# Attention: transposes and scores on halves of the array's rows, and the product of half a unit in one piece

### Which function is being tuned?

```python
def _attn_ref(q, k, v, w1, b1, w2):
    scores = scale * np.matmul(q, k.transpose(0, 1, 3, 2))
    ...
    scores = scores + bias.transpose(2, 0, 1)[None, :, :, :]
    scores = scores - np.max(scores, axis=-1, keepdims=True)
    attn = np.exp(scores)
    attn = attn / (np.sum(attn, axis=-1, keepdims=True) + 1e-09)
    return np.matmul(attn, v)
```

### What was edited?

Transposes of a full tile were nine of 128 rows each, the first head's four ahead of the scores and the other five behind them. Now they are 18 of 64 rows, alternating between lower and upper rows of the array, all behind the scores and behind one wait for both heads' normalization; the lower rows' results go to one PSUM bank (copied by ACT), the upper rows' to another (copied by DVE). Tile 0's scores were two matmuls over 128 rows into one buffer with one DVE instruction; now they are four over 64 rows into both buffers, with two DVE instructions on 64 partitions each. The product of half a unit is one piece, in the steps i = 0 and i = 2 of the next unit. ACT does its exponentials ahead of the copy in each step.

```diff
-    PRODUCT = {4: (0, 0, 0, 2), 0: (1, 0, 2, 5), 1: (1, 1, 0, 2), 2: (1, 1, 2, 4), 3: (1, 1, 4, 5)}
+    PRODUCT = {0: 0, 2: 1}
...
+                r, n = own(i, a), row(i, a)
                 nc.vector.tensor_tensor_reduce(
-                    out=probs(i, a).rearrange("p (c j) -> p c j", c=2),
-                    in0=score[a][:, :, 0:HALF],
+                    out=probs(i, a)[r].rearrange("p (c j) -> p c j", c=2),
+                    in0=score[a][r, :, 0:HALF],
...
-                        for a in heads(later(u, i, LEAD)[1]):
+                        for a in range(2):
                             bias_and_min(*later(u, i, LEAD), a)
-                    take_b(u, i)
+                    take_upper(u, i)
...
                 for i in range(TILES):
-                    take_a(u, i)
                     if u and i == 1:
                         take_out(u - 1, 0)
                     if u and i == 4:
                         take_out(u - 1, 1)
                     if later(u, i, 2):
                         exps(*later(u, i, 2))
+                    take_lower(u, i)
...
+            def turn_tile(u, i):
+                pe.wait_ge(normed, count(u, i, heads(i)[-1]))
+                wait(pe, taken_lower, step(u, i))
+                wait(pe, taken_upper, step(u, i))
                 if i == 1:
                     wait(pe, taken_r, u)
...
+                    one(turn[0], 0, both, at[0], 0)
+                    one(turn_r, edge + REM, both, FULL * P, 1).then_inc(turned_r, 1)
+                    for n in range(1, 2 * FULL):
+                        one(turn[0], REM * n, both, at[n], 0)
+                        one(turn[1], REM * (n - 1), both, at[n - 1], 1)
+                    pe.wait_ge(turned_r, FULL * u + i)
+                    one(turn_r, edge, both, FULL * P, 0)
+                    last = one(turn[1], REM * (2 * FULL - 1), both, at[-1], 1)
+                last.then_inc(turned, 1)
...
+                    for a in range(2):
+                        rows = slice(D * a, D * a + D)
+                        queries = q_rem[e][rows] if i == 0 else q[e][rows, P * (i - 1):P * i]
+                        last = nc.tensor.matmul(score[a][:, half, 0:HALF], queries, k[e][rows, cols], start=True, stop=True)
...
             for u in range(UNITS):
                 for i in range(TILES):
-                    if i:
-                        turn_first(u, i)
-                    else:
-                        turn_rem(u)
                     if later(u, i, LEAD):
                         scores(*later(u, i, LEAD))
-                    if i:
-                        turn_second(u, i)
-                    back, half, k0, k1 = PRODUCT[i]
-                    if u - back >= 0:
-                        product(u - back, half, k0, k1)
-            for i in range(TILES - 1):
-                _, half, k0, k1 = PRODUCT[i]
-                product(LAST, half, k0, k1)
+                    turn_tile(u, i)
+                    if i in PRODUCT and u:
+                        product(u - 1, PRODUCT[i], 0, STEPS)
+            for half in range(2):
+                product(LAST, half, 0, STEPS)
```

More of the change, by code:

```diff
@@ L399, in attention @@
     HEADS = 2 * FULL + 1
-    BLOCKS = 2 * FULL + 1
     WIDE = S + REM
@@ L418, in attention @@
         rinv = sb("rinv", [P, HEADS])
-        turned_p = [sb(f"pt{e}", [P, BLOCKS, WIDE]) for e in range(2)]
+        turned_p = [sb(f"pt{e}", [P, 2, STEPS, WIDE]) for e in range(2)]
         xo = [given.carried.b[:, S * e:S * e + S] for e in range(2)]
         score = [ps(f"score{a}", [P, 2, 512]) for a in range(2)]
-        turn_a = ps("turn_a", [P, 512])
-        turn_b = ps("turn_b", [P, 512])
+        turn = [ps(f"turn{n}", [P, 512]) for n in ("_lower", "_upper")]
         turn_r = ps("turn_r", [P, 512])
@@ L427, in attention @@
         padded = sem("padded")
[L428 to L431, removed]
+        turned = sem("turned")
+        turned_r = sem("turned_r")
+        taken_lower = sem("taken_lower")
+        taken_upper = sem("taken_upper")
         taken_r = sem("taken_r")
@@ L452, in probs, with own, count_biased, blocks @@
             return prob_rem[:, REM:REM + S] if i == 0 else prob[:, 2 * (i - 1) + a]
+        def own(i, a):
+            return slice(REM * a, REM * a + REM) if i == 0 else slice(0, P)
         def count(u, i, a):
             return HEADS * u + row(i, a) + 1
+        def count_biased(u, i, a):
+            return 2 * step(u, i) + a + 1
+        def blocks(t):
+            return t.rearrange("p a n c -> p (a n) c")
         def step(u, i):
@@ L479, in _ @@
                     for i in range(TILES):
-                        sp.wait_ge(biased, count(u, i, heads(i)[-1]))
+                        sp.wait_ge(biased, count_biased(u, i, 1))
                         given.load_bias(sp, u // B + 1, i)
@@ L527, in bias_and_min @@
                     dve.wait_ge(bias_loaded[i], 48 * (u // B + 1))
-                dve.wait_ge(scored, count(u, i, a))
+                dve.wait_ge(scored, count_biased(u, i, a))
+                r, n = own(i, a), row(i, a)
                 nc.vector.tensor_tensor_reduce(
-                    out=probs(i, a).rearrange("p (c j) -> p c j", c=2),
-                    in0=score[a][:, :, 0:HALF],
-                    in1=bias[:, row(i, a)].rearrange("p (c j) -> p c j", c=2),
+                    out=probs(i, a)[r].rearrange("p (c j) -> p c j", c=2),
+                    in0=score[a][r, :, 0:HALF],
+                    in1=bias[r, n].rearrange("p (c j) -> p c j", c=2),
                     scale=-(D ** -0.5), scalar=3.0e38, op0=ALU.add, op1=ALU.min,
-                    accum_out=low[:, row(i, a):row(i, a) + 1]).then_inc(biased, 1)
+                    accum_out=low[r, n:n + 1]).then_inc(biased, 1)
             def invert(u, i):
@@ L541, in invert, with take_upper @@
                 nc.vector.reciprocal(rinv[:, own], total_e[:, own]).then_inc(inverted, 1)
-            def take_b(u, i):
+            def take_upper(u, i):
                 to = turned_p[u % 2]
-                dve.wait_ge(turned_b, step(u, i) + 1)
+                dve.wait_ge(turned, step(u, i) + 1)
                 if i == 0:
                     wait(dve, summed, 2 * u - 2)
-                    nc.vector.tensor_copy(to[:, FULL:BLOCKS, 0:REM], turn_b[:, 0:STEPS * REM].rearrange("p (n c) -> p n c", c=REM)
-                                          ).then_inc(taken_b, 1)
-                else:
-                    at = REM + P * (i - 1)
-                    nc.vector.tensor_copy(to[:, FULL + 1:BLOCKS, at:at + P], turn_b[:].rearrange("p (n c) -> p n c", c=P)
-                                          ).then_inc(taken_b, 1)
+                    nc.vector.tensor_copy(blocks(to)[:, FULL:FULL + STEPS, 0:REM],
+                                          turn[1][:, 0:STEPS * REM].rearrange("p (n c) -> p n c", c=REM)).then_inc(taken_upper, 1)
+                else:
+                    at = REM + P * (i - 1) + REM
+                    nc.vector.tensor_copy(to[:, :, 0:FULL, at:at + REM],
+                                          turn[1][:].rearrange("p (a n c) -> p a n c", a=2, c=REM)).then_inc(taken_upper, 1)
             def take_r(u):
-                nc.vector.tensor_copy(turned_p[u % 2][:, FULL, REM:REM + FULL * P], turn_r[:]).then_inc(taken_r, 1)
+                nc.vector.tensor_copy(turned_p[u % 2][:, 0, FULL, REM:REM + FULL * P], turn_r[:]).then_inc(taken_r, 1)
             for i in range(LEAD):
-                for a in heads(i):
+                for a in range(2):
                     bias_and_min(0, i, a)
@@ L579, in exps, with take_lower @@
                     n = row(i, a)
-                    act.wait_ge(biased, count(u, i, a))
+                    act.wait_ge(biased, count_biased(u, i, 1 if i == 0 else a))
                     nc.scalar.activation(probs(i, a), probs(i, a), ACT.Exp, scale=-1.0, bias=low[:, n:n + 1],
                                          accum_out=total[:, n:n + 1]).then_inc(exped, 1)
-            def take_a(u, i):
+            def take_lower(u, i):
                 to = turned_p[u % 2]
-                act.wait_ge(turned_a, step(u, i) + 1)
+                act.wait_ge(turned, step(u, i) + 1)
                 if i == 0:
                     wait(act, summed, 2 * u - 2)
-                    nc.scalar.copy(to[:, 0:STEPS, WIDE - REM:WIDE], turn_a[:, 0:STEPS * REM].rearrange("p (n c) -> p n c", c=REM)
-                                   ).then_inc(taken_a, 1)
+                    nc.scalar.copy(blocks(to)[:, 0:STEPS, WIDE - REM:WIDE],
+                                   turn[0][:, 0:STEPS * REM].rearrange("p (n c) -> p n c", c=REM)).then_inc(taken_lower, 1)
                 else:
                     at = REM + P * (i - 1)
-                    nc.scalar.copy(to[:, 0:FULL, at:at + P], turn_a[:].rearrange("p (n c) -> p n c", c=P)).then_inc(taken_a, 1)
+                    nc.scalar.copy(to[:, :, 0:FULL, at:at + REM],
```

(34 more changed lines are left out.)

### Where does the old version spend its time?

How to read it: one execution, slowest core, us unless ns; L and a number is a source line. 1 busy time by engine, 2 the same in 40 slices (tenths; PEclk the granted TensorE clock), 3 DMA queues, 4 the chain that set the end, 5 groups by cost and what they waited for, 6 DMA issues and landing times. The chain is left out here.

```text
span 1138.8 us, 19273 instructions
## 1 busy us (share of the span) xinstructions
PE 1083.9 (95%) x7854; PEld 918.7 (81%) x7854; DVE 438.1 (38%) x1045; ACT 398.8 (35%) x900; POOL 121.5 (11%) x230
## 2 busy tenths in 40 slices
PE   5669999999997999999999989999999999999998
PEld 2126555655656999999999989899998989999997
DVE  7946566566565532332233236221121212121121
ACT  6745655655654321121122136222121212122121
POOL 0014444444441000000000000000000000000000
PEclk9969999999998999999999989999999999999999
DMA  7751622425342251101111130201010110101000
GB/s 221 240 189 39 200 89 80 147 89 169 114 131 63 92 194 63 63 1 62 62 41 38 43 134 27 86 1 56 1 56 7 48 55 0 55 0 55 0 20 19
DMA packets 49874, 86.89 MB, mean 76 GB/s; under 512 B 7568, under 2 KB 29200, under 8 KB 49808
## 3 DMA queue, kind: packets, MB, share of 16 engines
q1 hardware_dynamic: 49808, 85.96, 22.8%
HBM read 56.18 MB, written 29.77 MB: 75 GB/s over the span
## 5 line engine op out<-in xcount | busy, mean ns | idle before, releaser
L958 PE MATMUL f_up<-f_x_h,f_up_h 128*128 128x288 f32 x576 | 171.7, 298 | 5.1 <-DVE f_up_l L899 5.1
L958 PE MATMUL f_up<-f_x_h,f_up_l 128*128 128x288 f32 x576 | 170.8, 297 | 0.0
L958 PE MATMUL f_up<-f_x_l,f_up_h 128*128 128x288 f32 x576 | 170.2, 296 | 0.0
L1117 DVE TENSOR_TENSOR f_prod<-f_up,f_gate 128x256 f32<-128x256 f32 x108 | 45.8, 424 | 279.0 <-ACT f_gate L1087 279.0
L1151 PE MATMUL f_up<-carried_y_h,f_up_h 128*128 128x256 f32 x480 | 135.8, 283 | 3.8 <-DVE f_up_l L1109 3.8
L1151 PE MATMUL f_up<-carried_y_l,f_up_h 128*128 128x256 f32 x480 | 136.4, 284 | 0.0
L1151 PE MATMUL f_up<-carried_y_h,f_up_l 128*128 128x256 f32 x480 | 135.7, 283 | 0.0
L531 DVE CUSTOM_DVE_ANT_0 at_prob<-at_score,ai_bias 128x576 f32<-128x576 f32 x128 | 91.9, 755 | 90.4 <-PE at_score L664 90.4
L958 PEld LDWEIGHTS f_up<-f_x_h,f_up_h 128*128 128x128 f32 x576 | 108.9, 189 | 5.6 <-DVE f_up_l L899 5.6
L958 PEld LDWEIGHTS f_up<-f_x_l,f_up_h 128*128 128x128 f32 x576 | 109.4, 190 | 0.0
L958 PEld LDWEIGHTS f_up<-f_x_h,f_up_l 128*128 128x128 f32 x576 | 109.1, 189 | 0.0
(11 more groups left out here) (98 smaller groups left out, 1898.4 us busy)
## 6 DMA issues: line engine op xcount, KB each, us to landing
ai_qkv<-in_qkv SPq DMA_DIRECT2D x16, 928.0 KB, 5.1
scratch_bias<-weights_raw SPq DMA_DIRECT2D x36, 295.5 KB, 3.3
ai_bias<-scratch_bias SPq DMA_DIRECT2D x16, 288.0 KB, 3.7
weights_raw<-in_moe_w SPq DMA_DIRECT2D x3, 1536.0 KB, 8.3
scratch_yh<-y_high SPq DMA_DIRECT2D x16, 288.0 KB, 2.2
scratch_yl<-y_low SPq DMA_DIRECT2D x16, 288.0 KB, 2.6
out<-f_o_sb SPq DMA_DIRECT2D x18, 256.0 KB, 2.0
ai_bias<-scratch_bias SPq DMA_DIRECT2D x16, 256.0 KB, 3.6
```

The costliest lines, as they stand in the source:

```text
L958: i = nc.tensor.matmul(up_ps[f % 2][m][:, 0:N], w[:, m * KD + k, f * P:f * P + P], x[e][:, k], start=(k == 0 and j == 0), stop=(k == KD - ...
L1117: nc.vector.tensor_tensor(prod[f % 2][:], up_ps[f % 2][1][:, 0:N], gate[f % 2][:], ALU.mult).then_inc(prod_done, 1)
```

### What were the times without the change?

| | |
|---|---|
| time, median of three | 1137.96 us |
| profiled execution: its own time / its span | 1140.62 us / 1138.8 us |
| busy over the span: PE / DVE / ACT / POOL | 95% / 38% / 35% / 11% |
| from 290 to 320 us (attention): PE / DVE / ACT / POOL | 28.97 / 18.84 / 17.46 / 12.25 us of 30 |
| granted TensorE clock in that stretch | 1.00 |
| last scores of the attention start | 340.7 us |

### Did it help?

Run time stayed within half a per cent, up by 0.43%.

The changed kernel takes 1143.0 us (1142.48 to 1143.95, five runs) against 1138.38 us (1137.24 to 1138.96, five runs): a ratio of 1.0043, 95% interval 1.0028 to 1.0057, or 4.6 us more. The forecast was 1141.3 us.

The account below looks back on a forecast made before the run. TensorE's full queues bound the attention, with waits for VectorE in steps without a product: 17.30 us a unit against 17.14, so 2.6 us more, plus about 1 us at the end; predicted 1141.3 us, range 1135 to 1149.

Parts of the forecast that it names:

- Transposes on row halves are cheaper, 18 in 0.54 us: Attention, TensorE: ten half-row transposes take 0.30 us, so 18 take 0.54 us, against about 1 us for nine full ones.
- Steps without a product wait for VectorE, 2.98 us each: Steps i = 1, 3, 4: TensorE has only 1.24 + 0.54 us of work and waits out VectorE's 2.98 us loop.
- The handoff from VectorE's last read to the next scores: Loop through VectorE in the attention: 0.15 us, added to 2.83 us from scores to last accumulator read.
- Steps with a product are bound by TensorE, 8.36 us for the two: Steps 2 and 0: 4.43 and 4.19 us of TensorE work, each less about 0.13 us of overlap, together 8.36 us.
- the price of one record: Product on TensorE: 0.121 us for each product record, so 20 records take 2.65 us.
- The steady sum, 17.30 us a unit and 2.6 us in all: Attention units: 3 x 2.98 + 8.36 = 17.30 us against 17.14, so 16 x 0.16 = 2.6 us more.
- The forecast's case for the other side: Attention: more matmul overlap and a 0.05 us handoff give about 16.9 us a unit, kernel 1134.5 us; chance of faster 0.22.
- The end, 1 us for both halves of the last product standing alone: End of the attention: about 1 us more, as both halves of the last product stand alone.
- the chain over exponentials and reciprocal: Five pieces, copy first: exponentials wait for transposes, VectorE's reciprocal delays its next bias instruction 0.3 to 0.5 us a step.

### Why was the prediction right, and which of its terms were not?

The forecast was slower by about 3 us; measured were 4.6 us (1138.38 to 1143.0 us, ratio 1.0043). (The forecast's own terms add up to 1137.96 + 2.6 + 1 = 1141.6 us, 0.3 above the 1141.3 that it states.) Direction and range came out, and so did the mechanism of the steady part: cheaper work on TensorE turns into waits for VectorE. That the sum came so close is partly luck, because two errors offset each other. The steady units, which the forecast charged with 2.6 us, cost nothing, and the end, which it put at 1 us, cost 3.0.

The main cause, in two parts. In the steady attention, TensorE's cheaper work is turned into waits: with the product bunched in two of five steps, the other three have too little work to cover the loop from the scores through VectorE's two bias instructions back to the freed score buffers. TensorE's busy time in 30 us fell from 28.97 to 23.45 us, and a unit of 17.14 us became one of 17.09: neither a gain nor a loss. The loss of 4.6 us then comes mostly from the end, where the last unit's products start later. By the traces 3.0 of the 4.0 us that the attention grew lie behind the last scores. With the last unit's product begun in front of VectorE's last copy, as it was before, the kernel took 1139.23 us, 1.0010 times the time before instead of 1.0043, which is 3.8 us less (2.4 of them at the end itself by the traces; the traces differ elsewhere too, where nothing was changed).

Point by point.

- *Transposes on row halves are cheaper, 18 in 0.54 us.* Right. The 18 start within 0.50 us. With five product pieces in both cases and the new order, row halves made a unit 14.78 us where full transposes made it 16.14. The Trainium skill has a rule that would explain why such pairs pay (TensorE: Matmul & The Clock Gate, Part 3: weight loads overlap matmuls in flight only when their row groups differ). The trace fits it as far as it goes: a pair of half transposes starts every 0.06 us, and the two weight loads of a pair start within 0.01 us of each other. That this overlap is the reason, no run here shows.
- *Steps without a product wait for VectorE, 2.98 us each.* Right as a mechanism, a little too large: 2.88, 2.88 and 2.97 us. The handoff from VectorE's last read to the next scores was taken as 0.15 us, from the handoff the other way (TensorE to VectorE). It is 0.05 us in two of the steps and 0.14 us in the third. That the loop bounds just these three steps was shown by shortening VectorE's second instruction from 0.75 to 0.45 us (it then leaves out half of the second head's scores; the kernel took 1130.01 us): those three lost 0.3 us each, the unit went from 17.09 to 16.19 us, and the two steps with a product stayed at 4.05 and 4.31 us.
- *Steps with a product are bound by TensorE, 8.36 us for the two.* Right: 4.05 + 4.31 = 8.36 us, and a product of 20 matmul records takes the 2.65 us that the price of one record gave.
- *The steady sum, 17.30 us a unit and 2.6 us in all.* This is the first step that failed: 17.09 us, so nothing is lost there. The gap of 0.21 us is that of the three waiting steps, nearly all of it the handoff. The forecast's case for the other side had the handoff of 0.05 us right. Its 16.9 us a unit was too low, as it also let matmul groups overlap more, which they did not (8.36 us for the two steps with a product).
- *The end, 1 us for both halves of the last product standing alone.* The second that failed: 3.0 us. I counted the last products' length and not what they wait for. The first half's product, in one piece, cannot begin before VectorE's copy of the edge blocks (which waits for the transposes of the last tile), so TensorE idled for 1.5 us ahead of it. Then, with a granted clock of 0.72 over 350 to 355 us, it needed 3.95 us instead of 2.65. With two key blocks put ahead of that copy the clock stayed at 1.00 in these stretches, and from the last scores to the feed-forward layer it was 20.6 us instead of 22.99 (20.00 in the kernel before). The clock is the less certain part: with the same end and the same wait, but tile 0's scores as before, it stayed at 1.00, and the distance was 21.69 us. So 1.7 us of the 3.0 come from the later products and 1.3 from a fall of the clock that not every execution has.
- *The start.* Not in the forecast at all. The first two units, much of them at granted clock 0.50, took 36.6 us against 35.5. There TensorE waits for VectorE in most steps, and tile 0's two bias instructions in place of one show: the first step is 4.02 us, and 3.23 with one instruction. Put back alone, tile 0's old scores gained nothing in all (1143.07 us), since a steady unit got 0.11 us longer. The start also differs by a microsecond or two between traces where no code differs (35.6 us in the run with the end as before), and so does the stage before the attention. Why, no run here settles.

The forecast left unsaid that the row halves and the order are worth much when the product is spread. With five pieces the same code takes 1107.61 us, 0.9733 of the time before. In parts: the order alone (scores, then all transposes, then the product; exponentials ahead of the copy) takes a unit from 17.14 to 16.14 us, row halves (with the copies and waits that go with them) from there to 14.78, and bunching the product back up to 17.09. Put into the old kernel by itself, the bunched product made a unit 18.92 us and the kernel 1166.26 us, since there another wait joins: tile 0's transposes stand ahead of the scores in TensorE's queue and wait for VectorE's copy.

ScalarE's new order is a needed part. Five pieces with the copy ahead of the exponentials took 1141.36 us: a product waits 1.07 us, twice a unit, for ScalarE to empty the output bank. My reason for that loss, the chain over exponentials and reciprocal, was mostly wrong, though its size was not.

### What carries over to other kernels?

In a software pipeline with in-order queues and one set of buffers, write down for each step both the work of the busiest engine and the loop through the engine that frees the buffer. In the steady units here each step lasted the longer of the two, so what counted was that the work was spread as evenly as the loop. A saving on the busy engine is only seen where the other loop leaves room: here cheaper transposes and a new order were worth 31 us with the product in five pieces, and in the steady units nothing with it in two. Price the last unit by itself: the work that elsewhere runs beside the next unit stands alone there, with the waits ahead of it.

### What did the runs show of the hardware?

A transpose of 128 rows done as two of 64 rows, alternating between the array's row halves and between PSUM banks, is about twice as fast: a pair started every 0.50 / 8 = 0.06 us, while full ones, with scores, transposes and product in the same order, started every 0.60 / 5 = 0.12 us (from 299.98 to 300.58 us in the trace of the kernel with the new order and full transposes). Whether the row halves or the two banks do it, no run separates. The Trainium skill demands the different banks (TensorEngine Tiling (Array Packing), Gotcha 1: PSUM Pressure, row tiles cannot use one bank at the same time); the kernel obeys it with a semaphore where both halves write the edge blocks' bank, and no run here tried it otherwise.

VectorE's bias instruction on 64 partitions took 0.75 us, as on 128; halving its columns took it from 0.75 to 0.45 us. At the end of the attention a wait of 1.47 us, after a stretch with gaps, was followed by a granted clock of 0.72 over the next 5 us in the changed kernel, and the product behind it took 3.95 us instead of 2.65. In the trace with tile 0's scores as before the same wait at the same place was followed by a clock of 1.00 and a product of 2.65 us. So such a wait can cost 1.3 us more than its own length, and does not always.
